# One routing table for ids and gates, and three pieces of work moved, in a fused attention and mixture-of-experts kernel

**Trace summary.** How to read it: one execution, slowest core, us unless ns; L and a number is a source line. 1 busy time by engine, 2 the same in 40 slices (tenths; PEclk the granted TensorE clock), 3 DMA queues, 4 the chain that set the end, 5 groups by cost and what they waited for, 6 DMA issues and landing times.

```text
span 818.5 us, 15177 instructions
## 1 busy us (share of the span) xinstructions
PE 805.2 (98%) x4803; PEld 727.6 (89%) x4804; DVE 490.2 (60%) x1001; ACT 292.4 (36%) x652; POOL 216.9 (27%) x193
## 2 busy tenths in 40 slices
PE   7999999999999999999999999999999999999996
PEld 7989899989999999999999999998888888888885
DVE  7888644758656764866486667727215535564352
ACT  6888513121212122122213123434315435444341
POOL 4496599222004000400130000051830111110101
PEclk9999999999999999999999999999999999999999
DMA  6998860020002001000200012225353643655100
GB/s 207 300 328 265 309 262 1 0 78 1 1 1 78 0 1 46 33 1 1 78 0 1 1 42 101 103 75 222 116 180 142 234 150 141 246 173 215 53 15 26
DMA packets 39809, 86.57 MB, mean 106 GB/s; under 512 B 4094, under 2 KB 13566, under 8 KB 39232
## 3 DMA queue, kind: packets, MB, share of 16 engines
q1 hardware_dynamic: 35568, 75.41, 26.9%
q0 software_dynamic: 3360, 10.23, 3.5%
q10 hardware_dynamic: 816, 0.12, 0.1%
HBM read 72.37 MB, written 14.16 MB: 106 GB/s over the span
## 4 chain that ended last, share of the span: by engine, by line
PE 93%; DVE 3%; DMA 1%; issue 1%; ACT 1%; SPq 0%; DVEq 0%; POOLq 0%; ACTq 0%
PE ps L1025 27%; PE ps L1023 27%; PE ps L1024 27%; PE ps L958 3%; PE ps L1170 2%; PE ps L993 2%; PE ps L978 1%; PE ps L1090 1%; PE ps L952 1%; DMA vt<-vW 1%; PE ps L1208 0%; DVE xraw L1354 0%; PE ps L1200 0%; DMA out<-osb,sidx 0%; DVE ssq L1291 0%
## 5 line engine op out<-in xcount | busy, mean ns | idle before, releaser
L1023 PE MATMUL ps<-xn_hi,GV_hi 128*128 128x384 f32 x576 | 194.2, 337 | 0.7 <-DVE xn_lo L1359 0.7
L1025 PE MATMUL ps<-xn_hi,GV_lo 128*128 128x384 f32 x576 | 193.3, 336 | 0.0
L1024 PE MATMUL ps<-xn_lo,GV_hi 128*128 128x384 f32 x576 | 192.9, 335 | 0.0
L1023 PEld LDWEIGHTS ps<-xn_hi,GV_hi 128*128 128x128 f32 x576 | 108.2, 188 | 3.8 <-DVE xn_lo L1359 1.0
L1024 PEld LDWEIGHTS ps<-xn_lo,GV_hi 128*128 128x128 f32 x576 | 108.2, 188 | 2.7
L1025 PEld LDWEIGHTS ps<-xn_hi,GV_lo 128*128 128x128 f32 x576 | 108.1, 188 | 0.0
L792 ACT ACTIVATE sig<-ps 128x384 f32<-128x384 f32 x71 | 35.0, 492 | 169.7 <-PE ps L1025 140.4
L1416 DVE CUSTOM_DVE_ANT_0 ps<-ysb,wrb 128x512 f32<-128x512 f32 x120 | 92.0, 766 | 6.0 <-ACT ysb L805 1.0
L798 ACT ACTIVATE h_hi<-ps 128x384 fp32r<-128x384 f32 x72 | 35.4, 492 | 164.6 <-DVE ps L1386 164.6
L1025 PE MATMUL ps<-Wo_hi,h_lo 128*128 128x512 f32 x216 | 85.5, 396 | 0.0
L1024 PE MATMUL ps<-Wo_lo,h_hi 128*128 128x512 f32 x216 | 85.3, 395 | 0.0
(11 more groups left out here) (181 smaller groups left out, 1397.6 us busy)
## 6 DMA issues: line engine op xcount, KB each, us to landing
EW_raw<-w SPq DMA_DIRECT2D x32, 1024.0 KB, 6.0
vt<-vW SPq DMA_DIRECT2D x16, 512.0 KB, 5.0
y_rows<-ysb SPq DMA_DIRECT2D x6, 768.0 KB, 4.2
kt<-kT SPq DMA_DIRECT2D x47, 96.0 KB, 4.4
qraw<-qT SPq DMA_DIRECT2D x15, 288.0 KB, 3.7
xraw<-xT_rows SPq DMA_DIRECT2D x5, 768.0 KB, 5.7
xT_rows<-xo SPq DMA_DIRECT2D x12, 288.0 KB, 3.5
raw_out<-w_out SPq DMA_DIRECT2D x3, 1024.0 KB, 7.9
```

The lines of the kernel that those rows point to most:

```text
L1023: nc.tensor.matmul(out, a_hi, b_hi, start=start, stop=False)
L1024: nc.tensor.matmul(out, a_hi, b_lo, start=False, stop=False)
L1025: return nc.tensor.matmul(out, a_lo, b_hi, start=False, stop=stop)
```

**Old kernel.**

| | before |
|---|---|
| median of 3 runs | 820.76 us (820.6 to 821.14) |
| profiled execution, its own time | 820.69 us |
| its span | 818.5 us |
| TensorE busy (PE) | 805.2 us, 98% |
| VectorE busy (DVE) | 490.2 us, 60% |
| ScalarE busy (ACT) | 292.4 us, 36% |
| GpSimd busy (POOL) | 216.9 us, 27% |

**Reference program.**

```python
B, H, S, D = (4, 8, 576, 64)                      # attention
scores = where(0 <= i - j < 64, q @ k.T / sqrt(D), -1e9)
attn = exp(scores - max) / (sum(exp(scores - max)) + 1e-9)
x = (attn @ v).transpose(0, 2, 1, 3).reshape(2304, 512)
xn = x / sqrt(mean(x * x) + 1e-6) * rms_g         # MLP, d_ff = 1536
g = xn @ w_gate
x = (g * sigmoid(g) * (xn @ w_val)) @ w_out
logits = x @ wg2                                  # experts, E = 8, d_ff = 1024
e = argmax(logits); gate = softmax(logits)[e]
out = gate * (relu(x @ w1[e]) @ w2[e])
```

**Patch.** It has four parts.

1. One table of 78 columns (id, upper and lower half of the gate) in place of two. The gates of the late tokens are made ahead of their positions, the second lower half of slot 0 stands behind the table's operands, and the second product of slot 1 gets a PSUM bank of its own and runs in two halves around the transposes of slot 2.
2. ScalarE takes the first sigmoid ahead of the rounding of the first quarter of the output weights, which is cut in two; GpSimd subtracts each half once it is rounded.
3. Chunk 1's x is made in steps 7 to 10 of chunk 0, with its mean of squares in step 6. The reciprocal rms of chunk 0 has another place in memory.
4. The first unit's queries are laid out by VectorE (first head) and ScalarE (second head). The scale is in the head mask, and ScalarE runs an Exp ahead of its first work.

The diff, cut to its core:

```diff
-    return 3 + 2 * m                                       # split_wos(m)
+    return 2 + 2 * m
+SECOND_O_BANK = LOGIT_BANK
+FIRST_AHEAD = 1
-        first_rrms = Region(odd_at + 4 * (KD - 1) * CH).take("first_rrms", CH)
+        first_rrms = Region(first_at - 4 * CH).take("first_rrms", CH)
-        row_gate = Region(ysb_at).take("row_gate", TT, 2, COLS, dt=F32R)
+        entries = entries_.take("entries", TT, 3, COLS, dt=F32R)
...
                 # GpSimd: lay_out_q
-                                    heads[:, a:a + 1], SCALE, ALU.mult, ALU.mult).then_inc(qbd_ready, 1)
+                                    heads[:, a:a + 1], 1.0, ALU.mult, ALU.mult).then_inc(qbd_ready, 1)
                 # GpSimd: subtract_first_wo(half)
-                pool.wait_ge(wo_split, 1)
+                pool.wait_ge(first_rounded, half + 1)
...
             # ScalarE, start
+            act.wait_ge(heads_set, 4)
+            nc.scalar.activation(xo[1][:, 0:1], heads[:, 0:1], ACT.Exp)
...
+            def lay_out_first(cols, ready):
+                nc.scalar.activation(qbd[0][:, cols.start // WIN:cols.stop // WIN, WIN:2 * WIN],
+                                     qraw[0][:, cols].rearrange("p (i r) -> p i r", r=WIN),
+                                     ACT.Copy, scale=heads[:, 1:2]).then_inc(ready, 1)
+            act.wait_ge(q_first, 16)
+            lay_out_first(FIRST, qbd_first)
+            act.wait_ge(q_in[0], 16)
+            lay_out_first(REST, qbd_ready)
...
             # ScalarE, end of attention
             move_pt(UNITS - 1, 1)
+            sigmoid(0, 0, True)
             act.wait_ge(wo_in[0], 16)
-            nc.scalar.activation(Wo_hi[:, 0:OQ, :]..., raw_out[0][:]..., ACT.Copy).then_inc(wo_split, 1)
-            sigmoid(0, 0, True)
+            for half in range(2):
+                rows_ = slice(half * OQ // 2, (half + 1) * OQ // 2)
+                nc.scalar.activation(Wo_hi[:, rows_, :]..., raw_out[0][:, rows_, :]..., ACT.Copy).then_inc(first_rounded, 1)
             copy_o(UNITS - 1, 1, 8 * UNITS)
...
             # ScalarE (root) and TensorE (mean_squares), chunk
-                    if f == MS_AT and not last:
+                    if f == MS_AT - first * FIRST_AHEAD and not last:
...
             # TensorE, sum_y of chunk 0
-                    pe.wait_ge(wo_split, 2)
+                    pe.wait_ge(wo_split, 1)
...
             # TensorE, slots 0 and 1
             second_product(0, 0, slice(0, KF2 // 2))
-            into_table(TABLE_BANK, row_id[:], 2)
+            slot_table()                    # 18 products of 3 * COLS columns, waits for rows_ready 4
+            hidden_T(1)
             second_product(0, 0, slice(KF2 // 2, KF2))
-            hidden_T(1)
-            into_table(GATE_BANK, row_gate[:].rearrange("p t i c -> p t (i c)"), 4)
+            second_product(1, 0, slice(0, KF2 // 2), SECOND_O_BANK)
             rows_T(2, 2, 16)
-            second_product(1, 0)
+            second_product(1, 0, slice(KF2 // 2, KF2), SECOND_O_BANK)
...
             # VectorE, start: one head of two; heads hold SCALE * (a == b)
-                for a in range(2):
-                    nc.vector.tensor_scalar(qbd[0][..., a * WIN:(a + 1) * WIN], qraw[0]..., heads[:, a:a + 1], SCALE, ALU.mult, ALU.mult)
+                nc.vector.tensor_scalar(qbd[0][..., 0:WIN], qraw[0]..., heads[:, 0:1], 1.0, ALU.mult, ALU.mult).then_inc(ready, 1)
...
             # VectorE, chunk
-                    if f == XN_AT:
+                    xn_at = XN_AT - first * FIRST_AHEAD
+                    if f == xn_at:
                         invert_rms(c + 1)
-                    if f >= XN_AT:
-                        norm_rows(c + 1, f - XN_AT, 1 - par)
+                    if xn_at <= f < xn_at + KD:
+                        norm_rows(c + 1, f - xn_at, 1 - par)
...
             # VectorE, slots 0 and 1
             choose(NCH - 1, ps[:, LOGIT_BANK, 0:TPC * E].rearrange("p (t e) -> p t e", e=E))
+            gate_sums(late, 2)
+            gates(late)
             positions(NCH - 1, RANK_BANK)
...
-            hidden_T_lo(0)
+            hidden_T_lo(0, (0,))
             link(v.tensor_tensor(in_tile[:], ...))
-            v.tensor_tensor(row_id[:], in_tile[:], per_token(tok_id1[:], COLS), ALU.mult).then_inc(rows_ready, 1)
+            dve.wait_ge(y_stored, 16 * NCH + 16)
+            for i, part in enumerate((tok_id1[:], gate_hi[:].bitcast(F32), gate_lo[:].bitcast(F32))):
+                v.tensor_tensor(entries[:, :, i, :], in_tile[:], per_token(part, COLS), ALU.mult).then_inc(rows_ready, 1)
             make_pick(slice(EARLY, TT), rows_ready)
+            hidden_T_lo(0, (1,))
...
             ids_of(slice(HEAD, SLOTS), TABLE_BANK, ids_ready)
-            gates(late)
-            dve.wait_ge(y_stored, 16 * NCH + 16)
-            for i, part in enumerate((gate_hi, gate_lo)):
-                v.tensor_tensor(row_gate[:, :, i, :], in_tile[:], per_token(part[:].bitcast(F32), COLS), ALU.mult).then_inc(rows_ready, 1)
-
+            gates_of(slice(HEAD, SLOTS), *(ps[:, TABLE_BANK, i * COLS:i * COLS + SLOTS - HEAD] for i in (1, 2)))
+            hidden_T_lo(1, (0,))
             rows_out(0, 0, None)
-            hidden_T_lo(1)
-            dve.wait_ge(table_ready, 2)
-            gates_of(slice(HEAD, SLOTS), ps[:, GATE_BANK, 0:SLOTS - HEAD], ps[:, GATE_BANK, COLS:COLS + SLOTS - HEAD])
+            hidden_T_lo(1, (1,))
             rows_lo(2, 0)
-            rows_out(1, 1, None)
+            rows_out(1, 1, None, SECOND_O_BANK)
```

More of the change, by code:

```diff
@@ L95 @@
 RDEN_AT = BPJ * P
-RANK_BANK, TABLE_BANK, GATE_BANK, LOGIT_BANK = 3, 7, 2, 2
+RANK_BANK, TABLE_BANK, LOGIT_BANK = 3, 7, 2
 H_BANK, X_BANK, O2_BANK, HT_BANK = 0, 3, 4, 5
-LAST_O_BANK = GATE_BANK
+LAST_O_BANK = LOGIT_BANK
+SECOND_O_BANK = LOGIT_BANK
 LAST_T_BANKS = LOGIT_BANK, RANK_BANK, TABLE_BANK
 MS_AT, XN_AT = 7, KF - KD
+FIRST_AHEAD = 1
 ONEHOT_AT, RANK_AT = 6, 9
@@ L278, in build @@
         over, started, start_of, tile_at = rb.take("over", E, TT), rb.take("started", TT, E), rb.take("start_of", TT), rb.take("tile_at", TT)
-        in_tile, row_id = rb.take("in_tile", TT, COLS), rb.take("row_id", TT, COLS, dt=F32R)
+        in_tile = rb.take("in_tile", TT, COLS)
         assert rb.at <= sig_at
-        row_gate = Region(ysb_at).take("row_gate", TT, 2, COLS, dt=F32R)
+        entries_ = Region(ysb_at)
+        entries = entries_.take("entries", TT, 3, COLS, dt=F32R)
+        assert entries_.at <= first_at
         rb = Region(sig_at)
@@ L299, in build @@
         q_first, qbd_first = sem("q_first"), sem("qbd_first")
-        heads_set = sem("heads_set")
+        heads_set, first_rounded = sem("heads_set"), sem("first_rounded")
         g_scaled, v_scaled = sem("g_scaled"), sem("v_scaled")
@@ L809, in _ @@
             move_pt(UNITS - 1, 1)
+            sigmoid(0, 0, True)
             act.wait_ge(wo_in[0], 16)
-            nc.scalar.activation(Wo_hi[:, 0:OQ, :].rearrange("p k d -> p (k d)"), raw_out[0][:].rearrange("p k d -> p (k d)"),
-                                 ACT.Copy).then_inc(wo_split, 1)
-            sigmoid(0, 0, True)
+            for half in range(2):
+                rows_ = slice(half * OQ // 2, (half + 1) * OQ // 2)
+                nc.scalar.activation(Wo_hi[:, rows_, :].rearrange("p k d -> p (k d)"), raw_out[0][:, rows_, :].rearrange("p k d -> p (k d)"),
+                                     ACT.Copy).then_inc(first_rounded, 1)
             copy_o(UNITS - 1, 1, 8 * UNITS)
@@ L1202, in last_logits, with slot_table @@
                 last.then_inc(late_logits, 1)
-            def into_table(bank, per_token, ready):
-                pe.wait_ge(rows_ready, ready)
+            def slot_table():
+                pe.wait_ge(rows_ready, 4)
                 for t in range(TT):
-                    last = nc.tensor.matmul(ps[:, bank, 0:per_token.shape[2]], pick[:, t, :], per_token[:, t, :],
+                    last = nc.tensor.matmul(ps[:, TABLE_BANK, 0:3 * COLS], pick[:, t, :],
+                                            entries[:, t, :, :].rearrange("p i c -> p (i c)"),
                                             start=(t == 0), stop=(t == TT - 1))
@@ L1261, in lay_out_first @@
             def lay_out_first(cols, ready):
-                for a in range(2):
-                    nc.vector.tensor_scalar(qbd[0][:, cols.start // WIN:cols.stop // WIN, a * WIN:(a + 1) * WIN],
-                                            qraw[0][:, cols].rearrange("p (i r) -> p i r", r=WIN),
-                                            heads[:, a:a + 1], SCALE, ALU.mult, ALU.mult).then_inc(ready, 1)
+                nc.vector.tensor_scalar(qbd[0][:, cols.start // WIN:cols.stop // WIN, 0:WIN],
+                                        qraw[0][:, cols].rearrange("p (i r) -> p i r", r=WIN),
+                                        heads[:, 0:1], 1.0, ALU.mult, ALU.mult).then_inc(ready, 1)
             of_half = [(slice(a * WIN, (a + 1) * WIN), slice(a * WIN, a * WIN + KEYS)) for a in range(2)]
@@ L1270, in _ @@
```

(19 more changed lines are left out.)

**After the run.** The edit hardly moved the run time (-0.19%).

The changed kernel takes 819.15 us (median of 20 runs, 817.36 to 822.32), the kernel before 820.68 us (20 runs, 819.57 to 822.03). The ratio is 0.9981 with a 95% interval of 0.9972 to 0.9989: 1.5 us (0.9 to 2.3) or 0.2% faster. The forecast was 817.1 us, with a range of 816.0 to 818.8 us. The profiled execution took 817.95 us (span 815.7 us) against 820.69 us (818.5 us).

The account below looks back on a forecast made before the run. TensorE, busy 98% of the span, was taken to bound the kernel. Start 0.3 + chunk 0 1.0 + chunk 1 0.7 + routing tables 1.7 = 3.7 us, from 820.76 to 817.1 us, range 816.0 to 818.8 us.

Parts of the forecast that it names:

- One table in place of two: Routing tables: one of 78 columns should cost 1.9 to 2.4 us, removing 1.4 to 1.9 us, say 1.7; ready about in time.
- First sigmoid ahead of the rounding of the output weights: Chunk 0: sigmoid stands behind a 1.91 us ScalarE rounding; put first, TensorE's whole 1.0 us wait should go.
- Chunk 1's x one step earlier: Ahead of chunk 1: last normalised part of x lands 0.7 us late; one step (6.3 us) earlier it is in time.
- Nothing else added to TensorE: Whole kernel: condition on the 3.7 us sum, that the change adds no other time to TensorE.
- First queries on two engines: Start: two VectorE instructions (0.73 us) precede first scores; one half on ScalarE at the same time saves 0.3 us.
- The way to the other side: TensorE waits some 2 us for the table, GpSimd's weight halves hold chunk 0 another 2 us: 821.5 us; chance slower 0.02.

**Why the prediction was wrong.**

The forecast was 3.7 us faster (817.1 us); measured were 1.5 us (0.9 to 2.3), 819.15 us. The main cause: two losses that the sum did not hold eat more than half of the gain. VectorE, put beside GpSimd, makes TensorE wait 1.7 us in chunk 0, and TensorE stalls by 0.7 to 1.1 us where it leaves its loop over slots. With GpSimd held back until VectorE's first row is made, 36 idle instructions put into TensorE's program and all else kept, both losses are gone and the kernel takes 817.53 us (6 runs), 3.5 us (2.4 to 4.8) less than the kernel before. That this meets the forecast of 3.7 us is in part luck: the parts of that sum were off in both directions, as follows. The traces in which TensorE's clock stayed at 2.4 GHz from 100 to 560 us say the same of the two losses: from the end of attention to the end of the span the kernel before took 734.6 and 733.1 us, the changed one 733.4 and the one without both losses 731.3 us.

**One table in place of two (forecast 1.7 us, range 1.4 to 1.9): right, a little small.** 18 products of 78 columns take 1.94 us, those of 26 and 52 took 1.91 and 1.93, so a whole table goes: 2.0 us. VectorE's longer chain of operands was ready in time, as forecast: TensorE does not wait ahead of the table.

**First sigmoid ahead of the rounding of the output weights (forecast 1.0 us): the wait goes, the time does not.** Alone on the kernel before it gives a ratio of 1.0006 (0.9991 to 1.0020), and the wait ahead of chunk 1 grows from 0.7 to 1.9 us. GpSimd's first subtraction still began 8.7 us behind TensorE's sum of squares at the end of attention (8.8 us in the kernel before), so TensorE and VectorE moved 1 us towards GpSimd's work. The wait itself was also no constant: in a second trace of the kernel before, where ScalarE's rounding did not have to wait for the weights, it was absent; over five traces with the late sigmoid it averaged 0.7 us.

**Chunk 1's x one step earlier (forecast 0.7 us): this step failed.** The forecast said that x, made one step earlier, is there in time; that took VectorE's work to last no longer in the new place. In the new place VectorE's multiplication, rounding and subtraction of the first row take 1.54, 1.09 and 2.65 us instead of 0.61, 0.36 and 0.56, each ending just behind an instruction of GpSimd; the hidden product of the step stands behind them and TensorE waits 1.7 us for it. Alone on the kernel before this part makes it slower, ratio 1.0014 (1.0004 to 1.0024). With GpSimd held back until the first row is made, rounding and subtraction take 0.36 and 0.56 us and the wait is 0.2 us. VectorE's instructions that read or write PSUM keep their 0.56 us beside GpSimd, and the reciprocal, which reads one operand from SBUF, its 2.54 us. The Trainium skill, page "SBUF — State Buffer", section "Who interferes with whom", says that a VectorE instruction with two SBUF inputs contends with a GpSimd instruction that reads SBUF, and that one in a two-port mode shuts GpSimd out or is shut out by it for a whole instruction, by order of issue. The trace agrees for the multiplication and the subtraction, which have two SBUF inputs; for the rounding it agrees if that runs in such a mode, which no row shows.

The profile before held the warning: the same multiplication of the first row stood there with 1.16 us, against 0.61 us in the three rows that follow, while GpSimd's last strip was running:

```profile
145.05 2.40 POOL L563 TENSOR_TENSOR GV_lo<-GV_raw,GV_hi 128x1024 fp32r<-128x1024 f32 x1
146.70 1.16 DVE L1354 SCALAR_TENSOR_TENSOR xraw<-xraw,gvec,ssq 128x384 f32<-128x384 f32 x1
152.62 0.61 DVE L1354 SCALAR_TENSOR_TENSOR xraw<-xraw,gvec,ssq 128x384 f32<-128x384 f32 x1
```

The prediction took GpSimd's lateness for a risk to the weights that TensorE needs, and gave that a price of 2 us; it did not ask what GpSimd's instructions do to VectorE's.

**"Nothing else added to TensorE": this step failed too.** A table less makes TensorE's program 18 products with their weight loads shorter. In all six traces of kernels with one table and an unpadded program, the first tile behind the loop over slots takes 12.95 to 13.36 us instead of 12.3; in six with two tables never; and with 36 idle increments between the products of slots 0 and 1, which restore the length, it takes 12.3 us again, in two traces. So the position of the code is the cause, as far as one length of padding can show it. By what mechanism was not shown. The Trainium skill, page "Runtime: NRT & Kernel Launch", section "Instruction fetch mechanics", states that a taken branch to code outside of what is held has to wait for a fetch, which would fit a stall that comes and goes with position; no run here looks into the fetching of instructions.

**First queries on two engines (forecast 0.3 us): right for the first product, too small for the end of attention.** TensorE begins 0.33 us earlier (3.69 instead of 4.02 us). Alone it gives 1.1 us (0.4 to 1.9) by the times, and the end of attention comes 0.8 us earlier in the mean of the traces. Of the other 0.5 us, 0.3 us are shorter waits among the attention products; why they are shorter is open.

Summed from the means of the traces: 0.8 (start) + 2.0 (table) + 0.7 (wait at 97 us) + 0.6 (wait ahead of chunk 1) - 1.7 (new wait) - 0.9 (stall) = 1.5 us, inside the measured 0.9 to 2.3.

The way to the other side that the forecast named (TensorE waits 2 us for the one table and 2 us for GpSimd's weight halves) did not come about, and its terms add up to 821.1 us from 817.1, not to the 821.5 us that it stated.

The range of 816.0 to 818.8 us was too narrow in another way: it was set around one trace. Executions of one kernel lie 2 to 5 us apart, in part because TensorE's granted clock fell to 1.2 GHz for 3.4 us or more around 552 us in some of them and not in others.

**What to carry to other kernels.**

Before work of VectorE is moved, look at what GpSimd does in the new place: VectorE's multiplication, rounding and subtraction from SBUF to SBUF were up to almost seven times as long there, though a reciprocal and all work on PSUM were not, and one stretched instance in the old profile (1.16 against 0.61 us) told it. When one engine's wait is removed, ask which engine does not move with it. A kernel that becomes shorter by a few dozen instructions can lose a microsecond at a loop's end; a tile that takes longer than its neighbours with no releaser is the sign, and idle instructions hidden behind queued products are a test that costs one run.

**What the runs showed of the hardware.**

- The time of 18 products with 128x128 float32r weights does not depend on their width here: 1.91, 1.93 and 1.94 us for 26, 52 and 78 columns, 0.11 us each.
- VectorE's instructions of 128x384 beside GpSimd: the multiplication with two SBUF operands took up to 2.35 us instead of 0.61, the rounding up to 2.45 instead of 0.36, the subtraction up to 2.65 instead of 0.56; the reciprocal kept 2.54 us and those with a PSUM operand 0.56 us.
- GpSimd is slowed as well: its rounding of 128x1024 takes 1.36 us between VectorE's stretched instructions, and 1.05 us otherwise.
- TensorE's clock fell to 1.2 GHz for 3.4 us in the stretch with the 24 products of 8 columns in some executions, which cost 1.6 us in one of them, and in another for 6.8 us. It fell likewise 0.8 and 1.2 us behind the end of a wait of 1.8 and of 1.9 us ahead of chunk 1 (two traces of two), but not behind one of 1.1 us there, and in none of the four traces with the 1.7 us wait in chunk 0.
- 36 semaphore increments between queued products cost TensorE nothing that the trace shows (30.47 against 30.46 us).
